# Mish network of an attention, mixture-of-experts and Mish kernel: three numerator buffers, and another order of the exponential, the rounding and the remainder of a chunk

**Profile.** One profiled execution on the slowest core, in us unless ns is written; L12 is line 12 of the kernel. 1 busy time (PEld: TensorE's weight loads), 2 busy tenths in 40 slices (PEclk: granted clock), 3 DMA queues, 4 the chain that ended last, 5 costly groups with the idle time before them and its releaser, 6 DMA issues.

```text
span 766.6 us, 13282 instructions
## 1 busy us (share of the span) xinstructions
PE 756.2 (99%) x4240; PEld 626.5 (82%) x4241; DVE 508.1 (66%) x908; ACT 284.5 (37%) x595; POOL 312.7 (41%) x333
## 2 busy tenths in 40 slices
PE   8999999999999999999999999999999999999997
PEld 6888878888888888888888888877888888888886
DVE  6879875454544545454544545478999988888876
ACT  7898713222104012040031200355655555545443
POOL 5789839493816509156092918511210020000000
PEclk9999999999999999999999999999999999999999
DMA  5897436472723516326063624011110110010001
GB/s 172 284 312 251 136 77 207 133 228 78 244 69 122 178 41 214 101 96 205 27 205 111 210 80 124 28 56 29 36 47 1 55 56 1 0 56 1 1 1 55
DMA packets 49730, 82.93 MB, mean 108 GB/s; under 512 B 18320, under 2 KB 22480, under 8 KB 49680
## 3 DMA queue, kind: packets, MB, share of 16 engines
q10 hardware_dynamic: 13600, 33.96, 13.6%
q1 hardware_dynamic: 31648, 33.90, 13.5%
q0 software_dynamic: 4432, 14.43, 6.7%
HBM read 66.02 MB, written 16.26 MB: 107 GB/s over the span
## 4 chain that ended last, share of the span: by engine, by line
PE 90%; DVE 7%; ACT 2%; issue 1%; DMA 0%; DVEq 0%; ACTq 0%
PE bank L1480 22%; PE bank L1462 22%; PE bank L1536 14%; PE bank L1556 9%; PE bank L1561 4%; PE bank L1344 4%; PE bank L1446 4%; PE bank L1318 3%; PE bank L1327 3%; PE bank L1353 2%; PE bank L1439 2%; DVE recd L1236 1%; DVE nume L1238 1%; DVE nume L1270 1%; DVE recd L1234 1%; DVE gT L1247 1%
## 5 line engine op out<-in xcount | busy, mean ns | idle before, releaser
L608 POOL TENSOR_TENSOR wgt<-stage,wgt 128x1024 f32 (+1 forms) x64 | 151.2, 2401 | 101.5 <-ACT wgt L780 101.4
L1480 PE MATMUL bank<-wgt,hT 128*128 (+1 forms) x744 | 185.4, 398 | 0.0
L1462 PE MATMUL bank<-wgt,xT 128*128 (+1 forms) x732 | 179.2, 393 | 0.0
L1462 PEld LDWEIGHTS bank<-wgt,xT 128*128 128x128 f32 x732 | 135.1, 188 | 26.5
L1480 PEld LDWEIGHTS bank<-wgt,hT 128*128 128x128 f32 x744 | 135.2, 188 | 25.5
L780 ACT ACTIVATE wgt<-stage 128x1024 f32 (+1 forms) x64 | 61.5, 1045 | 253.3 <-PE bank L1480 251.2
L1536 PE MATMUL bank<-x2T,wgt 128*128 128x512 f32 (+1 forms) x588 | 138.6, 386 | 0.6 <-DVE nume L1238 0.5
L1536 PEld LDWEIGHTS bank<-x2T,wgt 128*128 128x128 f32 x588 | 108.4, 188 | 23.9 <-DVE nume L1238 1.9
L1556 PE MATMUL bank<-wgt,gT 128*128 128x512 f32 x384 | 97.4, 392 | 1.0 <-ACT gT L840 1.0
L1556 PEld LDWEIGHTS bank<-wgt,gT 128*128 128x128 f32 x384 | 71.2, 188 | 16.5 <-ACT gT L840 2.1
L1193 DVE TENSOR_SCALAR h<-bank 128x512 f32<-128x512 f32 x62 | 42.9, 691 | 62.0 <-PE bank L1462 61.8
(11 more groups left out here) (185 smaller groups left out, 996.4 us busy)
## 6 DMA issues: line engine op xcount, KB each, us to landing
stage<-in_moe_w ACTq DMA_DIRECT2D x48, 512.0 KB, 3.9
stage<-in_moe_w SPq DMA_DIRECT2D x16, 512.0 KB, 5.6
y_dram<-y_sb SPq DMA_DIRECT2D x31, 256.0 KB, 2.5
stage<-in_moe_w_in ACTq DMA_DIRECT2D x8, 512.0 KB, 4.6
stage<-in_moe_w_out ACTq DMA_DIRECT2D x8, 512.0 KB, 4.0
v_in<-in_v SPq DMA_DIRECT2D x8, 384.0 KB
out<-o_sb SPq DMA_DIRECT2D x12, 256.0 KB, 2.3
k_in<-in_k SPq DMA_DIRECT2D x7, 396.0 KB, 5.2
```

Of the source, the lines that this page charges most:

```text
L608: nc.gpsimd.tensor_tensor(cols(parity, 1, u * UNIT, UNIT), stage[:, u, :], cols(parity, 0, u * UNIT, UNIT).bitcast(fp32), ALU.subtract).th ...
L1462: ins = T.matmul(HA[half][:], xT[:, a, c, :], cols(par, b, c * F + half * 512, 512), start=c == 0 and n == 0, stop=c == NC - 1 and n == 2)
L1480: ins = T.matmul(YB[kk % 2][:], hT[:, a, c, :], cols(par, b, NC * UNIT + c * DM, DM), start=c == 0 and n == 0, stop=c == F // P - 1 and n ...
```

**Starting point.**

| | us |
|---|---|
| median of 3 executions (lowest to highest) | 768.49 (768.03 to 768.77) |
| profiled execution, own time | 768.32 |
| profiled execution, span of the trace | 766.6 |
| TensorE (PE) busy, of the span | 756.2 (99%) |
| VectorE (DVE) busy | 508.1 (66%) |
| ScalarE (ACT) busy | 284.5 (37%) |

**Reference program.**

```python
def _moe2_ref(x, w_in, w_out):
    h = x @ w_in
    sp = np.where(h > 20.0, h, np.log1p(np.exp(np.minimum(h, 20.0))))
    g = h * np.tanh(sp)
    return (g @ w_out).astype(np.float32)
```

**Change tried.** nume, which holds n and later g, gets a third buffer. On ScalarE the exponential of chunk fg comes before the rounding of g of chunk fg - 2; before, the rounding of g of chunk fg - 1 stood between the reciprocal of chunk fg and the exponential of chunk fg + 1. On VectorE the numerator of chunk fg follows its clamp directly, and the remainder of chunk fg - 2 comes behind it. For chunk 1 the three operations that finish g (`finish_ratio`) come before the clamp of chunk 2.

```diff
-    nume = [mish.tensor(f"nume{i}", [P, GRP], fp32) for i in range(2)]
+    nume = [mish.tensor(f"nume{i}", [P, GRP], fp32) for i in range(3)]
...
@@ scalar
                     nc.scalar.activation(expv[p][:], hid_bank(fg)[:], ACT.Exp).then_inc(exp_ready, 1)
-                    if fg == 1:
-                        act.wait_ge(y_stored[0], 16 * ((SLOTS + 1) // 2))
-                        act.wait_ge(y_stored[1], 16 * (SLOTS // 2))
-                        round_g(0)
+                if fg == 1:
+                    act.wait_ge(y_stored[0], 16 * ((SLOTS + 1) // 2))
+                    act.wait_ge(y_stored[1], 16 * (SLOTS // 2))
+                    round_g(0)
+                if fg == 2:
+                    round_g(1)
+                if 4 <= fg < NCH + 2:
+                    round_g(fg - 2)
+                if fg < NCH:
                     act.wait_ge(nume_ready, fg + 1)
-                    nc.scalar.activation(recd[p][:], nume[p][:], ACT.Ln, bias=ones1[:, 1:2]).then_inc(ln_ready, 1)
+                    nc.scalar.activation(recd[p][:], nume[fg % 3][:], ACT.Ln, bias=ones1[:, 1:2]).then_inc(ln_ready, 1)
...
-                if 2 <= fg <= NCH:
-                    round_g(fg - 1)
@@ vector
-                if fg == 1:
-                    finish_ratio(0)
+                if fg in (1, 2):
+                    finish_ratio(fg - 1)
                 if fg < NCH:
                     dve.wait_ge(exp_ready, fg + 1)
                     V.tensor_scalar(expv[p][:], expv[p][:], EXP_MAX, None, ALU.min).then_inc(clamped, 1)
-                if fg == 1:
-                    split_g(0)
-                if 3 <= fg < NCH + 2:
+                    dve.wait_ge(clamped, fg + 1)
+                    wait(dve, gT_ready, fg - 2)
+                    V.scalar_tensor_tensor(nume[fg % 3][:], expv[p][:], 2.0, expv[p][:], ALU.add, ALU.mult).then_inc(nume_ready, 1)
+                if fg in (1, 2):
+                    split_g(fg - 1)
+                if 4 <= fg < NCH + 2:
                     split_g(fg - 2)
-                if fg < NCH:
-
-                    dve.wait_ge(clamped, fg + 1)
-                    wait(dve, gT_ready, fg - 1)
-                    V.scalar_tensor_tensor(nume[p][:], expv[p][:], 2.0, expv[p][:], ALU.add, ALU.mult).then_inc(nume_ready, 1)
...
-                if 2 <= fg <= NCH:
+                if 3 <= fg <= NCH:
                     finish_ratio(fg - 1)
```

More of the change, by code:

```diff
@@ L839, in round_g @@
                 wait(act, down_used, fg - 1)
-                nc.scalar.activation(gT[fg % 2][:, 0, :], nume[fg % 2][:], ACT.Copy).then_inc(g_rounded, 1)
+                nc.scalar.activation(gT[fg % 2][:, 0, :], nume[fg % 3][:], ACT.Copy).then_inc(g_rounded, 1)
             for fg in range(NCH + 3):
@@ L1235, in finish_ratio @@
                 dve.wait_ge(ratio_ready, 3 * fg + 2)
-                V.tensor_tensor(recd[q][:], nume[q][:], recd[q][:], ALU.mult).then_inc(ratio_ready, 1)
+                V.tensor_tensor(recd[q][:], nume[fg % 3][:], recd[q][:], ALU.mult).then_inc(ratio_ready, 1)
                 dve.wait_ge(ratio_ready, 3 * fg + 3)
-                V.scalar_tensor_tensor(nume[q][:], recd[q][:], -1.0, hid_bank(fg)[:], ALU.mult, ALU.mult).then_inc(g_ready, 1)
+                V.scalar_tensor_tensor(nume[fg % 3][:], recd[q][:], -1.0, hid_bank(fg)[:], ALU.mult, ALU.mult).then_inc(g_ready, 1)
             def split_w_out(u):
@@ L1246, in split_g @@
                 dve.wait_ge(g_rounded, fg + 1)
-                V.tensor_tensor(gT[fg % 2][:, 1, :], nume[fg % 2][:], gT[fg % 2][:, 0, :].bitcast(fp32),
+                V.tensor_tensor(gT[fg % 2][:, 1, :], nume[fg % 3][:], gT[fg % 2][:, 0, :].bitcast(fp32),
                                 ALU.subtract).then_inc(gT_ready, 1)
@@ L1255, in _ @@
                     dve.wait_ge(rec_ready, fg)
-                    V.scalar_tensor_tensor(expv[1 - p][:], nume[1 - p][:], 2.0, recd[1 - p][:], ALU.add, ALU.mult).then_inc(ratio_ready, 1)
-                if fg == 1:
-                    finish_ratio(0)
+                    V.scalar_tensor_tensor(expv[1 - p][:], nume[(fg - 1) % 3][:], 2.0, recd[1 - p][:], ALU.add, ALU.mult).then_inc(ratio_ready, 1)
+                if fg in (1, 2):
+                    finish_ratio(fg - 1)
                 if fg < NCH:
```

**After the run.** The kernel needs nearly the same time, 0.27% less.

The kernel after takes 766.47 us (median of 15 executions, 766.14 to 766.99) against 768.54 us (768.03 to 768.77) for the kernel before, measured beside it. The ratio is 0.9973 with a 95% interval of 0.9966 to 0.998: 2.07 us faster.

A forecast was written before the change was run, and what follows sets the result against it. TensorE was taken to bound the Mish stage, losing time only in the first group while g came late. From 768.49 us, less 2.34, plus 0.2 for chunk 2, less 0.1 for the tail: 766.2 us, range 765.5 to 767.3.

The forecast's parts named there:

- What could be won at most: First group, hidden part of chunk 4 to that of chunk 12: 47.30 us against 44.96 at full pace, 2.34 us lost.
- The exponential ahead of the rounding: First group: VectorE's 0.58 us idle a chunk goes, g of chunk 4 comes about 1.5 us earlier, later waits close.
- The first wait: TensorE's 0.57 us idle at chunk 1's rounding: g no longer behind chunk 2's clamp and numerator, over 1 us earlier, covers it.
- The charge for chunk 2: First group: chunk 2's rounding now stands behind a combine and the exponential of chunk 4, charged 0.2 us.
- The tail: Behind the last exponential: the same VectorE operations remain, so a gain of at most 0.1 us.
- The way to the other side: First group's roundings come after TensorE wants them, 0.6 us for three or four chunks: about 770.5 us; slower, chance 0.06.

The follow-up runs named there:

- all three kernels with it: The kernel after without chunk 1 finished first, chunk 46's remainder on GpSimd: 766.59 us; chunk 47's product in three-operand form too: 766.55; its PSUM product first instead: 765.78.

**Why the prediction was right, and where one step of it was not.**

The prediction was 766.2 us with a range of 765.5 to 767.3 us and a chance of 0.74 for faster by over 0.2%; the kernel took 766.47 us, 0.27% less than before. The main cause is the one that it named: TensorE stood still or slowed in the first group of the Mish network, since g came late, and the change brings g forward. Two of its parts do so: the exponential ahead of the rounding gained 1.28 us by itself, the third buffer with the numerator ahead of the remainder 1.75 us, and both together 2.48 us. The third part, finishing chunk 1 first, costs a little. From the hidden part of chunk 4 to that of chunk 12 the kernel before took 47.30 us and the kernel after 45.33 us, 1.97 us less, of 2.2 us less in the span.

**What could be won at most.** It was read from the gap between the stretch and TensorE's own pace behind it: 47.30 us less eight chunks of 5.44 us and three transposes of 0.48 us, so 2.34 us. That held to 0.02 us: two variants, one without the early finish of chunk 1 and one with a combine moved, took 44.98 and 44.96 us for the stretch. The idle times that the trace marks before PE's rows would have given only 1.07 us (0.57, 0.23 and 0.27); the first of them, 0.57 us, goes with 0.86 us lost from one hidden part to the next (6.30 us instead of 5.44). Distances between like starts are the better measure.

**The exponential ahead of the rounding.** It was to take away 0.58 us of VectorE's idle time a chunk and with it all later waits. With this move alone the kernel took 767.24 us against 768.52 us, PE's first wait of 0.57 us stayed, and the stretch was 1.46 us shorter, against 1.48 us of losses behind the first wait (2.34 - 0.86). So the step holds, but it is not the only cure: with the third buffer and the numerator first instead, the idle time of 0.58 us was still there, and the losses behind chunk 1 were down from 1.48 to 0.43 us. The prediction let g gain some 0.6 us on each chunk, 1.5 us by chunk 4. By chunk 4 it was 1.59 us, but on the way there it was 2.05, 0.79 and 0.85 us for chunks 1, 2 and 3: chunk 1 finished first ran ahead, chunk 2 lost most of that again, and chunk 3 gained only 0.06 us more, since the kernel before had no idle time ahead of chunk 4's clamp, where VectorE had a combine to do. That the sum came out so near is in part luck.

**The first wait.** This is the step that was wrong. The prediction put the end of PE's wait for chunk 1's rounding down to finishing chunk 1 first. It does end that wait, but so does the third buffer, which the prediction gave no gain at all; in the kernel after g of chunk 1 comes 2.05 us earlier (508.86 instead of 510.91 us), where the prediction had over 1 us, and about half of that is the third buffer's. With the third buffer and the numerator ahead of the remainder alone, the numerator of chunk 1 began at 504.00 us instead of 504.97 us, g of chunk 1 was ready at 509.96 instead of 510.91 us, PE's idle time was gone, though 0.31 of the 0.86 us were still lost to the remainder of chunk 1, and the kernel took 766.77 us. Finishing chunk 1 first, alone, took 768.82 us against 768.52 us: PE's wait moved to chunk 2 (0.58 us), and the one ahead of the hidden part of chunk 7 grew from 0.23 to 0.53 us. With chunk 1 left in its turn the kernel after took 766.04 us, where it had taken 766.47 us, and the stretch was 44.98 instead of 45.33 us. In all three pairs of kernels that differ by it alone, finishing chunk 1 first made the stretch 0.32 to 0.35 us longer. With two buffers the kernel after took 767.92 us, against 766.66 us beside it. So the two parts that pay are the exponential's place and the third buffer; they overlap, for alone they gain 1.28 and 1.75 us and together 2.48 us.

**The charge for chunk 2.** 0.2 us was charged, since its rounding now stands behind a combine and an exponential; it cost 0.35 us, which is most of why the kernel took 766.47 us and not the 766.25 us of the sum. The rounding ended at 516.17 us, about when PE wanted it, and the remainder, which wasn't thought of, at 518.21 us, 0.1 us late. It takes two things together. VectorE idles 0.85 us for chunk 2's reciprocal when chunk 1 is finished first, so that g of chunk 2 comes at 515.18 us and not at 514.24 us; and a combine stands ahead of its rounding and its remainder. Without either of them nothing was lost: with the combine moved one chunk on, the hidden parts of chunks 5 and 6 were 5.44 us apart instead of 5.79 us and the kernel took 766.34 us against 766.66 us.

**The tail.** At most 0.1 us was expected. From the hidden part of the last chunk to the end it was 18.15 us before and 18.03 and 18.12 us in two traces of the kernel after, so any gain is no larger than what these readings can tell apart. The two orders belong together there: the exponential first without the numerator first made the tail 0.19 us longer (18.34 us). There the remainder of the chunk before the last but one stands ahead of the last chunk's numerator and waits for a rounding that has moved behind the exponential, and the numerator began 4.70 us after the start of the last hidden part instead of 4.52 us.

**The way to the other side,** that each rounding comes after TensorE wants it, didn't happen. The nearest to it was chunk 2, whose rounding ended as PE wanted it and whose remainder was 0.1 us late.

**What to carry to other kernels.**

When TensorE is 99% busy, measure what is left by the distance between like starts in the stretch against the same distance where nothing waits, and then find the engine whose chain sets it. In a ring of engines, put first what starts the next item and last what only ends the old one; here a third buffer is what allowed that order, since the numerator would otherwise write over a g whose remainder isn't taken yet, and it must be priced with it. An item finished out of turn for its own sake can leave its engine idle for the next item's input, as here for 0.85 us, so try the change without it: here the simpler kernel was the faster one, by 0.35 us in the trace.

**What the runs showed of the hardware that had not been expected.**

A VectorE operation with both inputs in SBUF took 1.66 us instead of 0.69 us when it was issued 0.62 us after a GpSimd TENSOR_TENSOR of 1.73 us had begun; the form (TENSOR_TENSOR or SCALAR_TENSOR_TENSOR) made no difference (1.66 and 1.67 us), one that had begun 0.11 us ahead of GpSimd's took its 0.69 us, and so did one with an input in PSUM. The Trainium skill, page "SBUF — State Buffer", section "SBUF: two separate sides", says that VectorE operations with two SBUF inputs and GpSimd operations that read SBUF share a port pair as an exclusive lock, which whoever starts first holds for its whole instruction. The traces here agree: the operation ended 0.55 us behind GpSimd's row (756.49 against 755.94 us), which is most of a whole operation later. How long GpSimd's operation takes by itself no run here shows: in all three kernels with it, it began 0.11 us behind a VectorE operation with both inputs in SBUF, so a wait may be part of its 1.73 us.
